# Attention with two chained expert layers: the values weighed one step after the turn, the flip one step later again, and half of the turned probabilities copied by VectorE

## What was changed

In the attention's loop TensorE weighs step n-1 in iteration n, ahead of the turn, and flips step n-2. Odd iterations flip before they turn and then score, with `gate_parts` last; even iterations begin with `gate_sum`, turn, flip and score. ScalarE copies only the first 64 rows' window of the turned probabilities, VectorE the second (`keep_rest`), each with a semaphore of its own. VectorE divides step n-1 in iteration n before it masks step n+3. The places of `take_logits`, `keep_parts` and the row stores move to match. In the tail, the second half's `layer2` of experts 3 to 7 runs in one piece ahead of the first halves 6 to 8, `spread_slots(1)` follows them ahead of first halves 9 to 11, and both copying engines take their turns with the slots accordingly.

```diff
--- before.py
+++ after.py
@@ -229,7 +229,7 @@
         names = """const_step tables_step sp_passed act_passed dve_passed pool_passed wgate_in phi_in
           k_in0 k_in1 qa_in0 qa_in1 qb_in0 qb_in1 va_in0 va_in1 vw_in0 vw_in1 vf_in0 vf_in1 vf_in2 vl_in eps_set x_out0 x_out1 x_out2 x_out3 x_out4 x_out5
           parts_done parts_kept vsum_done vsum_kept means_ready kmax_ready kwin_step kmax_spread kwin_moved0 kwin_moved1
-          scored masked exped transposed pT_ready pv_done den_step normed
+          scored masked exped transposed pT_ready pT_part pv_done den_step normed
           x_turned x_kept part_done part_kept gated g_out
           r_step hits_ready tallied tally_kept picked full_ready full_counted at_tau tau_counted expert_known totals_ready totals_summed
           hot_ready ids_found idx_ready early_step
@@ -590,6 +590,7 @@
                 pe.wait_ge(s["exped"], n + 1)
                 if n > 0:
                     pe.wait_ge(s["pT_ready"], n)
+                    pe.wait_ge(s["pT_part"], n)
                 for i in range(H):
                     for wh in range(2):
                         q = slice(64 * wh, 64 * wh + 64)
@@ -606,6 +607,7 @@
                     pe.wait_ge(vw_in[b % 2], 16 * ((b + 1) // 2))
                 pe.wait_ge(s["means_ready"], n + 1)
                 pe.wait_ge(s["pT_ready"], n + 1)
+                pe.wait_ge(s["pT_part"], n + 1)
                 if n > 0:
                     pe.wait_ge(s["normed"], n)
                 for i in range(H):
@@ -666,23 +668,28 @@
             sum_windows(0, 7, 4, 8)
             join_windows(0, 7)
             score(2)
-            for n in range(NN):
-                turn(n)
-                if n == 1:
+            for n in range(NN + 1):
+                if n > 0:
+                    weigh(n - 1)
+                if n == 2:
                     pe.wait_ge(s["vsum_kept"], 1)
-                if n > 0:
-                    flip(n - 1)
-                if n + 3 < NN:
-                    score(n + 3)
-                gating = n > 0 and n % 2 == 0
-                if n > NN - 4:
-                    weigh(n)
-                if gating:
-                    gate_parts(n // 2 - 1)
-                if n <= NN - 4:
-                    weigh(n)
-                if gating:
-                    gate_sum(n // 2 - 1)
+                if n % 2 == 1:
+                    if n > 1:
+                        flip(n - 2)
+                    turn(n)
+                    if n + 3 < NN:
+                        score(n + 3)
+                    if n > 2:
+                        gate_parts((n - 3) // 2)
+                else:
+                    if n > 2:
+                        gate_sum((n - 4) // 2)
+                    if n < NN:
+                        turn(n)
+                    if n > 1:
+                        flip(n - 2)
+                    if n + 3 < NN:
+                        score(n + 3)
                 if n % NT in (2, 4) and n // NT < B - 1:
                     pe.wait_ge(s["masked"], 2 * (n + 2) + 2)
                     if n % NT == 2:
@@ -1004,12 +1011,10 @@
                     combine(twin(m) + 4, m % 6, 0, HD, HD)
 
             first_halves(0, 6)
-            layer2(1, 3, 5)
+            layer2(1, 3, E)
             first_halves(6, 9)
-            layer2(1, 5, E)
-            first_halves(9, 10)
             spread_slots(1)
-            first_halves(10, HALVED // 2)
+            first_halves(9, HALVED // 2)
             for m in range(HALVED // 2):
                 pe.wait_ge(s["comb_odd"] if m % 2 else s["comb_even"], (HALVED // 2 + m - 6) // 2 + 1)
                 combine(twin(m), m % 6, HD, DM, 0)
@@ -1047,7 +1052,7 @@
                 act.wait_ge(s["transposed"], n + 1)
                 if n > 1:
                     act.wait_ge(s["pv_done"], n - 1)
-                a.copy(pT[n % 2][0:KC, :, :], ps[0:KC, 4:6, :].rearrange("p a (b c) -> p (a b) c", c=64)
+                a.copy(pT[n % 2][0:KC, 0:H, :], ps[0:KC, 4, :].rearrange("p (b c) -> p b c", c=64)
                        ).then_inc(s["pT_ready"], 1)
 
             def keep_parts(m):
@@ -1074,22 +1079,24 @@
             keep_windows(0, 7)
             exps(1, range(H))
             for n in range(NN):
+                if n > 2 and n % 2 == 0:
+                    take_logits((n - 4) // 2)
+                keep(n)
+                if n > 1:
+                    store_x(n - 2)
+                if n + 2 < NN:
+                    exps(n + 2, range(3))
                 if n > 2 and n % 2 == 1:
-                    take_logits(n // 2 - 1)
-                keep(n)
-                if n > 0:
-                    store_x(n - 1)
+                    keep_parts((n - 3) // 2)
                 if n + 2 < NN:
-                    exps(n + 2, range(H // 2))
-                if n > 0 and n % 2 == 0:
-                    keep_parts(n // 2 - 1)
-                if n + 2 < NN:
-                    exps(n + 2, range(H // 2, H))
+                    exps(n + 2, range(3, H))
                 if n % NT == 2 and n // NT < B - 1:
                     keep_windows(n // NT + 1, s_bank(n + 2))
-            store_x(NN - 1)
+            take_logits((NN - 4) // 2)
+            store_x(NN - 2)
             keep_parts(NN // 2 - 1)
             take_logits(NN // 2 - 1)
+            store_x(NN - 1)
 
 
             R = slice(0, TB * SLOTS)
@@ -1207,9 +1214,9 @@
                            ).then_inc(s["comb_even"], 1)
 
             keep_slots(0)
-            halves(0, 0, 10)
+            halves(0, 0, 6)
             keep_slots(1)
-            halves(0, 10)
+            halves(0, 6)
             halves(1)
 
 
@@ -1274,6 +1281,13 @@
                 w.tensor_copy(xTs[n // 2 % 2][:, :, n % 2 * P:(n % 2 + 1) * P], ps[:, 7, :].rearrange("p (c d) -> p c d", c=DC)
                               ).then_inc(s["x_kept"], 1)
 
+            def keep_rest(n):
+                dve.wait_ge(s["transposed"], n + 1)
+                if n > 1:
+                    dve.wait_ge(s["pv_done"], n - 1)
+                w.tensor_copy(pT[n % 2][0:KC, H:2 * H, :], ps[0:KC, 5, :].rearrange("p (b c) -> p b c", c=64)
+                              ).then_inc(s["pT_part"], 1)
+
             def keep_vsum(b, bank):
                 dve.wait_ge(s["vsum_done"], b + 1)
                 if b > 0:
@@ -1312,16 +1326,21 @@
             kmaxes(1, 0)
             keep_vsum(0, 7)
             masks(2)
-            for n in range(NN):
+            for n in range(NN + 1):
                 if n > 0:
-                    keep_x(n - 1)
+                    norms(n - 1)
+                if n % 2 == 0 and n < NN:
+                    keep_rest(n)
+                if n > 1:
+                    keep_x(n - 2)
+                if n % 2 == 1:
+                    keep_rest(n)
                 if n + 3 < NN:
                     masks(n + 3, n)
-                norms(n)
-                if n == NN - 3:
+                if n == NN - 2:
                     dve.wait_ge(s["g_out"], EARLY // 2)
                     prefer(0, EARLY, early_go)
-                if n == NN - 2:
+                if n == NN - 1:
                     early_go(first_hits(0, EARLY))
                 if n == 0:
                     kmaxes(1, 1)
@@ -1594,9 +1613,9 @@
                                   ).then_inc(s["comb_odd"], 1)
 
             take_spread(0)
-            halves(0, 1, 11)
+            halves(0, 1, 9)
             take_spread(1)
-            halves(0, 11)
+            halves(0, 9)
             halves(1)
 
 
```

## The computation

```python
# attention, 4 batches x 8 heads x 768 rows x 64
k_sum = k.reshape(B, H, nb, block, D).max(axis=3)       # block 32, nb 24
v_sum = v.reshape(B, H, nb, block, D).mean(axis=3)
mask_l = np.abs(pos[:, None] - pos[None, :]) < window   # window 16
scores_all = concat([where(mask_l, scale * q @ k.T, -1e9), scale * q @ k_sum.T + log(block)])
a = exp(scores_all - max); a = a / (a.sum + 1e-9)
x = a @ concat([v, v_sum])                              # -> 3072 rows x 512
# hard mixture: 8 experts, 384 rows each, the (row, expert) pairs taken in order of x @ w_gate
out[mask] = relu(x[mask] @ w1[e]) @ w2[e]               # 512 -> 1024 -> 512
# soft mixture: 32 slots, 4 for each expert
d = softmax(x @ phi, over rows); slot_out = mlp_e(d.T @ x)
return softmax(x @ phi, over slots) @ slot_out
```

## The kernel as it stood

| measure | before |
| --- | --- |
| median of three runs | 657.47 us |
| the profiled execution, time / span | 657.2 / 655.4 us |
| busy, share of the span: TensorE / VectorE / ScalarE / GpSimd | 88% / 45% / 31% / 18% |
| mean granted TensorE clock, share of full speed | 0.958 |
| the chain that ended last: TensorE / VectorE / issue / DMA | 79% / 12% / 3% / 2% |

### Profiler output for the unedited kernel

The page is one execution under the profiler, slowest core; times in us unless marked ns, Lnnn a source line. Parts: engine busy times, 40 slices in busy tenths (PEclk is TensorE's granted clock), DMA queues, the critical chain, the costliest instruction groups (busy, mean ns, idle before and its releaser), DMA issues.

```text
span 655.4 us, 13032 instructions
## 1 busy us (share of the span) xinstructions
PE 579.9 (88%) x4854; PEld 328.3 (50%) x4854; DVE 295.8 (45%) x1125; ACT 202.1 (31%) x660; POOL 116.7 (18%) x157
## 2 busy tenths in 40 slices
PE   3889888732499999999999999999999999998994
PEld 2666666621354464455455445446446546544453
DVE  4868687757735424533733643642440210001323
ACT  4988888810111131032022013113103113112112
POOL 5726333010200201202202022020110111002000
PEclk9999999975589999999999999999999999998997
DMA  8977661158513161460452331313043226307998
GB/s 357 415 295 255 243 250 52 67 230 356 199 65 129 48 257 29 153 256 3 146 188 100 128 98 80 126 51 129 21 158 129 83 97 258 128 3 260 403 370 278
DMA packets 22303, 112.99 MB, mean 172 GB/s; under 512 B 2608, under 2 KB 9392, under 8 KB 15600
## 3 DMA queue, kind: packets, MB, share of 16 engines
q1 hardware_dynamic: 16032, 98.97, 39.0%
q0 software_dynamic: 2768, 7.08, 3.8%
q10 hardware_dynamic: 3456, 6.29, 2.5%
HBM read 99.35 MB, written 12.98 MB: 171 GB/s over the span
## 4 chain that ended last, share of the span: by engine, by line
PE 79%; DVE 12%; issue 3%; DMA 2%; ACT 1%; POOL 1%; DVEq 0%; SPq 0%; POOLq 0%
PE ps L820 28%; PE ps L852 24%; DVE sc L1248 3%; PE ps L584 3%; PE ps L946 2%; DVE hit L1415 2%; PE ps L972 2%; PE ps L614 2%; PE ps L626 2%; PE ps L710 2%; PE ps L754 1%; PE ps L761 1%; PE ps L716 1%; DVE xo L1266 1%; PE ps L985 1%
## 5 line engine op out<-in xcount | busy, mean ns | idle before, releaser
L820 PE MATMUL ps<-xT,w1s 128*128 128x384 f32 x512 | 191.9, 509 | 0.0
L852 PE MATMUL ps<-w2s,hT 128*128 128x512 f32 x384 | 174.7, 600 | 0.0
L820 PEld LDWEIGHTS ps<-xT,w1s 128*128 128x128 f32 x512 | 90.5, 192 | 47.4 <-issue 5.4
L852 PEld LDWEIGHTS ps<-w2s,hT 128*128 128x128 f32 x384 | 69.7, 190 | 71.6 <-issue 69.3
L1099 ACT ACTIVATE hT<-ps 128x384 f32<-128x384 f32 x92 | 43.6, 489 | 158.8 <-PE ps L820 146.5
L1041 ACT ACTIVATE sc<-sc,nmax 128x120 f32<-128x120 f32 x192 | 73.2, 386 | 3.3 <-DVE nmax L1248 3.2
L521 POOL DMA_INDIRECT xg<-x_rows,idx x24 | 29.2, 1215 | 199.8 <-DVE idx L1383 166.7
L1099 ACT ACTIVATE yb<-ps 128x512 f32<-128x512 f32 x24 | 14.3, 597 | 123.1 <-PE ps L852 123.1
L1248 DVE CUSTOM_DVE_ANT_0 sc<-ps,mask 128x120 f32<-128x120 f32 x192 | 41.2, 273 | 8.2 <-PE ps L584 5.1
L1415 DVE TENSOR_TENSOR hit<-rm,piv 128x768 bf16<-128x768 f32 (+1 forms) x35 | 39.1, 1118 | 1.2
L1099 ACT ACTIVATE xT<-ps 128x384 f32<-128x384 f32 (+2 forms) x32 | 14.0, 490 | 79.0 <-PE ps L754 41.2
(11 more groups left out here) (251 smaller groups left out, 659.4 us busy)
## 6 DMA issues: line engine op xcount, KB each, us to landing
w1s<-w SPq DMA_DIRECT2D x8, 2048.0 KB, 7.5
w2s<-w SPq DMA_DIRECT2D x8, 2048.0 KB, 7.6
units<-v SPq DMA_DIRECT2D x7, 2048.0 KB, 11.9
units<-v SPq DMA_DIRECT2D x10, 1024.0 KB, 10.3
vwin<-vw SPq DMA_DIRECT2D x8, 1024.0 KB, 12.6
x_rows<-xo ACTq DMA_DIRECT2D x24, 256.0 KB, 3.5
vwin<-vw SPq DMA_DIRECT2D x2, 2048.0 KB, 12.2
out<-units SPq DMA_DIRECT2D x16, 256.0 KB, 3.3
```

The costliest lines, as they stand in the source:

```text
L820: i = mm(ps[:, 2 + fc % 2, 0:CAP], lhsT=w1s[:, c, fc * P:(fc + 1) * P], rhs=xT[:, c, :], start=c == 0, stop=c == DC - 1)
L852: i = mm(ps[:, 4 + j, :], lhsT=hT[:, fc, j * P:(j + 1) * P], rhs=w2s[:, fc, :], start=fc == 0, stop=fc == FC - 1)
```

## Measured

Change in run time: +0.63%.

The changed kernel took 660.46 us (median of ten executions, 658.67 to 663.36) against 657.03 us before (median of ten). The ratio is 1.0063, with a 95% interval of 1.0045 to 1.0081: slower by 0.6%, where 1.4% faster was forecast. The profiled execution took 658.76 us, with a span of 657.0 us at a mean granted clock of 0.956; it is the second shortest of the ten, so its trace shows less of the loss than the median has.

The account below looks back on a forecast made before the run. No engine was full; the ring of score, masks, division and flip held the attention loop, and the new step would be bound by VectorE and TensorE together. 657.5 - 8 (steady steps) - 1 (tail) = 648.5 us, range 643 to 656.

Parts of the forecast that it names:

- the wait of the flip for the division goes: Attention loop, 60 to 120 us: TensorE's largest wait, 6.5 of its 8.6 idle us, stands before the flip and should go.
- VectorE can take half of the copy: Attention loop: VectorE takes on about 0.6 us of copying a step, reaching 4.4 us a step beside TensorE's 4.3.
- the step shrinks by 0.4 us: Attention loop: a steady step of 5.0 us was estimated to take 4.6 us, hand-overs between VectorE and TensorE included.
- 8 us over some 20 steady steps: Attention loop: the gain of 0.4 us a step, taken over some 20 steady steps, was to save 8 us.
- one ring of engines: Attention loop: score, masks, division and flip form one ring, since VectorE divides only after masking the step just scored.
- the last steps hardly change: End of the attention loop: the last steps were expected to hardly change, so no gain was counted there.
- the tail gains 1 us by ending its second spread sooner: Tail: with the last layer in one piece, the second spread ends about 1 us before its 641.1 us, gaining about 1 us.

## Looking back

### Why the prediction was wrong

A gain of 9 us was forecast (648.5 us, 643 to 656); the change lost 0.63%, 657.0 to 660.5 us.

**Main cause.** The reordered attention loop gained on the steady steps and gave it back, and more, in waits that the old order had hidden. Two of them are shown by runs: the wait for the load of the next batch's values (3 MB into the buffer that the last step of a batch has just weighed), and the place of the routing's first tables, which VectorE makes among the last steps. With the first third of that load issued three steps sooner, and the tables moved behind the last copy, the changed kernel took 657.41 us, a ratio of 1.0010 (0.9990 to 1.0031) for the 1.0063 (1.0045 to 1.0081) of the change: five of the six thousandths that were lost, or 3.5 us. Each edit alone gave about 1.004 (1.0039 and 1.0037); those intervals overlap the change's, so the split between the two is less sure than their sum. In reverse, the kernel before with nothing but its two later value loads issued one step later lost 9.4 us (666.14 us, ratio 1.0135). So these two explain why the change is slower than the kernel before. They do not explain the other 9 us, the forecast gain, which is still missing when both are mended.

**That the wait of the flip for the division goes: right.** TensorE waited 12.0 us for it in 13 pieces between 15 and 140 us before, and not at all after.

**That VectorE can take half of the copy, 4.4 us a step beside TensorE's 4.3, without harm: right as far as a run shows.** The copy took 684 ns each, and with ScalarE copying everything again the new order took 661.75 us (ratio 1.0072), no better.

**That the step shrinks by 0.4 us: right in the middle of the loop, not at its end.** Between two sums of the windows (six steps), the wait taken off, the profile has 28.5 us (62.41 - 30.89 - 3.07) for 30.0 us before, and 28.6 for 31.3 us: 0.26 and 0.44 us a step. From the last of these sums to the last gate sum it has 48.5 us (93.58 to 142.07) for 44.6 before (92.88 to 137.50), and with the early load and the late tables 46.4 us (92.81 to 139.17). One weighing, 1.1 us, stood ahead of the sum in the old order and stands behind it in the new one; the rest is a loss.

**That this makes 8 us over some 20 steady steps: this step failed.** It treated the loop as one ring of engines, and multiplied the gain of one step by their number. There is a second ring, once per batch: last weighing of a batch, load of the values into its buffer, sum of the windows, weighings of the batch between, next load. In the old trace the load's larger part landed at 61.3 and 91.8 us and the sums started at 61.6 and 92.9, so the slack was 0.3 and 1.1 us, and it could have been read there. The new order weighs a step later and leaves the sum in its iteration: the loads were issued 1.0 and 1.5 us later, and TensorE was at the sums 2.3 and 1.9 us sooner. It stood 3.1 and 2.6 us. The greater part of these waits is thus the forecast gain itself, which could not pass, and the sums came 0.8 and 0.7 us later than before. Opening this ring was not enough. With the load made early alone the first sum came 3.3 us sooner than in the changed kernel, and TensorE next waited 1.5 us for the key windows and 2.1 us inside a score; that edit alone brought back 1.6 us in the median. With the late tables as well the first sum came 2.9 us sooner than in the kernel before and the next one at the same time as there.

**That the last steps hardly change: wrong.** VectorE makes tables for 20 row tiles there (1.7 us) ahead of a division. In the new order TensorE waited for it: from the flip of step 20 to the last flip took 9.1 us, and 7.8 us with the tables later. TensorE also waited 1.7, 1.0 and 1.6 us, at 119, 127 and 135 us, for VectorE's copy of the flipped rows, the largest row of waits in the new order (4.3 us, for 2.0 before). VectorE's added copy is not the reason, since these waits stand when ScalarE copies everything again (1.7, 1.0 and 1.6 us). Only the third shrank with the late tables (to 0.2 us); the others were not traced further.

**That the tail gains 1 us by ending its second spread sooner: it hardly reaches the end.** From the first product of the last layer (618.87 us before, 620.71 after) the spread's copy starts 21.8 us later before and 20.7 after, as forecast. The last copy of the output ends 28.0 and 27.4 us later, and the end of the span comes 36.5 and 36.3 us later, for the stores behind the last copy took 8.5 us before and 8.9 after. First halves that used to run ahead of the spread now run behind it. This is read from the traces; the tail was not changed alone.

**The clock.** In the changed kernel's profile the granted clock fell to half for 3 to 4 us behind each of the two waits. The Trainium skill, on its page "TensorE: Matmul & The Clock Gate" in the section "HAM oscillation — how this bites in real kernels", advises an order that keeps TensorE busy so that the clock holds, and there the trace agrees: with matmuls in the waits the clock stayed at 1.00 from 60 to 100 us. Yet that kernel took 662.3 us (ratio 1.0064): the matmuls outlasted the loads and held the sums up by 1.9 and 1.2 us, and the clock fell in the last steps instead. So the clock adds to the scatter, and what it adds to the loss was not isolated.

**What stays open.** 1.0010 is not the 0.986 of the forecast. The combined kernel still had stops of 2.1 us at 24 us, 1.6 us for key windows and 2.4 us inside a score, a low clock behind the last of these, and the longer stretch behind the last sum. Whether the loop's gain would come through with these gone too was not tried; nor was the stop inside a score traced to its cause, for which the profile shows no releaser.

### What to carry to other kernels

Before a loop of engines is tightened, list the rings that close once per batch, through buffers and loads, and read their slack from the trace: issue of the load, its duration, first use. Here it was 0.3 and 1.1 us, and an order that weighs one step later used it up. Moving a stage by one iteration moves every buffer release behind it. Splitting the load by what is free sooner took this wait away here, but most of what it freed was spent on the next waits in line; so follow a shortened step to the end of the stage before multiplying it by the number of steps.

### What the runs showed of the hardware

The clock fell behind stops of TensorE of 2.1 to 3.6 us, but not behind every one: in the single execution of 654.98 us with the late tables, a wait of 2.8 us that ended at 61.4 us was followed by full clock, and so was one of 2.1 us that ended at 26.7 us in the changed kernel. Over ten executions of the changed kernel the mean granted clock was 0.941 to 0.956 and the time 658.67 to 663.36 us, and the three longest times had the three lowest clocks. A change of 0.6% is thus as large as the scatter of one kernel, and a single execution (654.98 us, for a median of 659.38 with the same kernel) misleads. The 2 MB part of a value load took 11.8 to 12.5 us from issue to landing in the kernel before and in the changed one.
